# Seven dot products a weighed tile in place of a gate pass between two mixtures of experts

**Trace summary.** One profiled execution on the slowest core, in us unless ns is written; L12 is line 12 of the kernel. 1 busy time (PEld: TensorE's weight loads), 2 busy tenths in 40 slices (PEclk: granted clock), 3 DMA queues, 4 the chain that ended last, 5 costly groups with the idle time before them and its releaser, 6 DMA issues. The chain is left out here.

```text
span 1137.5 us, 29741 instructions
## 1 busy us (share of the span) xinstructions
PE 1083.8 (95%) x7969; PEld 875.7 (77%) x7970; DVE 641.5 (56%) x1348; ACT 272.1 (24%) x528; POOL 333.5 (29%) x486
## 2 busy tenths in 40 slices
PE   5988888999999999999999999989999999999997
PEld 4767676888888888888888888856678888877786
DVE  2778696463553643634636446317886236666863
ACT  3556311121212121212121212115211221112112
POOL 2004443332232322323323323220133223333332
PEclk9999899999999999999999999999999999999999
DMA  8999937786775875866858666559287547777973
GB/s 318 327 382 357 324 118 202 208 246 182 213 213 139 218 207 145 246 174 179 235 151 228 198 154 197 139 132 241 83 263 233 183 137 214 239 233 233 292 230 109
DMA packets 126990, 242.33 MB, mean 213 GB/s; under 512 B 17454, under 2 KB 70878, under 8 KB 126960
## 3 DMA queue, kind: packets, MB, share of 16 engines
q1 hardware_dynamic: 48608, 108.84, 29.3%
q10 hardware_dynamic: 61728, 90.25, 24.7%
q0 software_dynamic: 16624, 42.88, 17.1%
HBM read 165.97 MB, written 76.73 MB: 213 GB/s over the span
## 5 line engine op out<-in xcount | busy, mean ns | idle before, releaser
L1632 PE MATMUL moe_ps_h<-weights,moe_x_hi 128*128 (+1 forms) x640 | 251.4, 393 | 4.0 <-DVE moe_h_turned L1741 2.1
L1632 PE MATMUL moe_ps_y<-weights,moe_h_hi 128*128 (+1 forms) x616 | 247.5, 402 | 6.3 <-issue 3.9
L1633 PE MATMUL moe_ps_h<-weights,moe_x_hi 128*128 (+1 forms) x640 | 249.6, 390 | 0.0
L1633 PE MATMUL moe_ps_y<-weights,moe_h_hi 128*128 (+1 forms) x616 | 240.4, 390 | 0.0
L1750 DVE SCALAR_TENSOR_TENSOR moe_h_lo<-moe_h_moved,moe_h_hi 128x256 fp32r<-128x256 f32 x308 | 110.3, 421 | 227.5 <-ACT moe_h_hi L1712 227.4
L1637 PE MATMUL moe_ps_h<-weights,moe_x_lo 128*128 (+1 forms) x640 | 171.5, 390 | 0.1
L1712 ACT ACTIVATE moe_h_hi<-moe_h_moved 128x1024 fp32r<-128x1024 f32 x77 | 81.7, 1062 | 365.1 <-PE moe_ps_y L1637 294.2
L150 DVE TENSOR_TENSOR weights<-stage,weights (+1 forms) x128 | 156.7, 1225 | 19.7 <-DVE weights L144 19.7
L1637 PE MATMUL moe_ps_y<-weights,moe_h_lo 128*128 (+1 forms) x616 | 152.1, 389 | 0.0
L1632 PEld LDWEIGHTS moe_ps_h<-weights,moe_x_hi 128*128 128x128 f32 x640 | 120.6, 188 | 34.7 <-issue 7.8
L1741 DVE STREAM_TRANSPOSE moe_h_turned<-moe_ps_h 128x512 f32<-128x512 f32 x160 | 107.5, 699 | 58.1 <-issue 33.4
(11 more groups left out here) (273 smaller groups left out, 887.9 us busy)
## 6 DMA issues: line engine op xcount, KB each, us to landing
stage<-in_w SPq DMA_DIRECT2D x128, 512.0 KB, 4.6
h_d<-moe_h_turned ACTq DMA_DIRECT2D x80, 512.0 KB, 3.1
moe_h_moved<-h_d ACTq DMA_DIRECT2D x320, 128.0 KB
v_sb<-in_v SPq DMA_DIRECT2D x24, 520.0 KB, 5.7
k_sb<-in_k SPq DMA_DIRECT2D x24, 368.0 KB, 5.7
x_d<-zero SPq DMA_DIRECT2D x27, 260.0 KB, 5.8
q_sb<-in_q SPq DMA_DIRECT2D x24, 256.0 KB, 4.5
x_d<-x_sb ACTq DMA_DIRECT2D x24, 256.0 KB, 5.6
```

What stands on the lines that cost most here:

```text
L1632: pe.matmul(out, a_hi, b_hi, start=(i == 0), stop=False)
L1633: pe.matmul(out, a_hi, b_lo, start=False, stop=False)
```

**Timings so far.**

| what | value |
|---|---|
| time, median of 3 runs | 1143.39 us (1141.33 to 1145.56) |
| the profiled execution | 1139.21 us, span 1137.5 us |
| TensorE (PE) busy | 1083.8 us, 95% |
| VectorE (DVE) busy | 641.5 us, 56% |
| ScalarE busy | 272.1 us, 24% |
| 420 to 500 us: TensorE and VectorE busy | 80.00 and 38.59 of 80 us |
| turn of h (L1741, 128x512) | x160, mean 699 ns |
| high part of a piece of weights (L144) | x124, mean 689 ns |
| low part of a piece of weights (L150) | x128, mean 1225 ns |
| low part of x (L1730, 128x512 out of PSUM) | x82, mean 671 ns |
| indirect scatter of the first mixture (L1611) | x51, mean 1635 ns |

**Computes.**

```python
def _moe2_ref(x, w_gate, w1, w2) -> np.ndarray:
    N, D = x.shape                                  # 3072, 512
    E = w_gate.shape[1]                             # 8
    logits = x @ w_gate
    expert_idx = np.argmax(logits, axis=1)
    logits_shift = logits - logits.max(-1, keepdims=True)
    probs = np.exp(logits_shift)
    probs /= probs.sum(-1, keepdims=True) + 1e-09
    gate_w = probs[np.arange(N), expert_idx]
    out = np.zeros((N, D), dtype=np.float32)
    for e in range(E):
        mask = expert_idx == e
        if not mask.any():
            continue
        xe = x[mask]
        h = np.maximum(xe @ w1[e], 0.0)             # 512 -> 1024
        ye = h @ w2[e]                              # 1024 -> 512
        out[mask] = gate_w[mask, None] * ye
    return out.astype(np.float32)

def reference(**kwargs):
    ...
    x = np.ascontiguousarray(attn_out.transpose(0, 2, 1, 3)).reshape(B * S, H * D)
    x = _moe_ref(x=x, **moe_kwargs)
    return _moe2_ref(x=x, **moe2_kwargs)
```

**Patch.** The gate pass over x2 is taken out, with its loads, turns, splits and products. Instead VectorE makes, for every weighed tile of the first mixture, seven dots of its 128 rows with the gate's columns 0 to 6, each less column 7 (the eighth logit is then zero for every token). They are written to the tail of the row, behind its 512 elements, and the adding scatter carries them along, so that the sums of the two experts' logits stand in memory beside x2. ScalarE writes the weighed tile to a buffer of its own, `weighed`, and copies it to `y` when the scatter before has landed; GpSimd scatters it when the dots are done, and a gather is issued behind the scatter. After the last scatter ScalarE's queue loads the logits. The differences of the gate's columns are made once on GpSimd, go through memory, and are broadcast to all partitions. Four low parts of weights of the second mixture are moved ahead of the choice of experts, and the order of the small steps between the mixtures is changed. Idle products that hold TensorE's clock are changed in number.

```diff
+    def load_logits(self, act, b):
+
+        lo, hi = AT2[b], AT2[b] + COUNT2[b]
+        rows = self.x2_d[(lo + 1) * P:(hi + 1) * P, DM:DM + E].rearrange("(t p) e -> p t e", p=P)
+        act.dma_start(self.lg[:, lo:hi, :], rows).then_inc(self.sem(f"g_lg{b}"), 16)
...
             x.load_first(sp, NSTAGE - 1)
+            sp.wait_ge(sem("place_done"), 3)
+            x.load_cols(sp, gate_d)
             x.load_rest(sp)
 
-            sp.wait_ge(sem("x2_whole"), 1)
-            for u in range(UNITS):
-                g.load(sp, u)
...
             x.gather(pool, EARLY)
-            x.scatter(pool, 0)
-            m = x.tiles(pool)
+            m = x.tiles_but_two(pool)
             pool.wait_ge(s("xt_done"), EARLY + 1)
             x.keep_gate(pool, EARLY)
             x.gather(pool, EARLY + 1)
-            x.pool_loop(pool, 1, m)
+            pool.wait_ge(s("xt_done"), EARLY + 2)
+            x.keep_gate(pool, EARLY + 1)
+            x.add_rows(pool, 0)
+            x.gather(pool, EARLY + 2)
+            x.free_row(pool, 0)
+            x.add_loop(pool, 1, m)
             pool.sem_inc(sem("x2_whole"), 1)
...
-            pe.wait_ge(sem("g_w"), 2)
-            g.keep_busy(pe, 10, 1)
-            for u in range(-3, UNITS - 4):
-                g.transposes(pe, u + 3)
-                if u < -1:
-                    g.keep_busy(pe, 1, 1)
-                if u >= 0:
-                    g.product(pe, u)
-                if u >= 2 and (u - 2) % DC == DC - 1:
-                    g.back(pe, (u - 2) // DC)
-            g.transposes(pe, UNITS - 1)
-            g.keep_busy(pe, 1, 1)
+            g.keep_busy(pe, 21, 0)
             g.ranks(pe, 0)
-            g.keep_busy(pe, 1, 1)
-            g.back(pe, 4)
-            g.product(pe, UNITS - 4)
-            g.keep_busy(pe, 3)
+            g.keep_busy(pe, 4)
             for i in range(3):
                 pe.wait_ge(sem("g_hot"), i + 1)
                 g.early_places(pe, i * 4, i * 4 + 4)
             pe.wait_ge(sem("g_hot_pool"), 1)
             pe.wait_ge(sem("g_hot"), 4)
             g.early_places(pe, 12, 16).then_inc(sem("g_placed"), 1)
-            g.keep_busy(pe, 2)
-            g.product(pe, UNITS - 3)
-            g.product(pe, UNITS - 2)
-            g.product(pe, UNITS - 1)
-            g.keep_busy(pe, 1, cols=256)
-            g.back(pe, 5)
-            g.keep_busy(pe, 1)
+            g.keep_busy(pe, 6)
+            g.ranks(pe, 1)
+            g.keep_busy(pe, 3)
             pe.wait_ge(sem("g_place_read"), 1)
             z.x_transposes(pe, 0)
-            g.ranks(pe, 1)
+            g.keep_busy(pe, 2)
+            z.first_product(pe, 0)
+            z.x_transposes(pe, 1, second=True)
             pe.wait_ge(sem("g_hot"), 5)
             g.places(pe, 0, COUNT2[0])
-            z.first_product(pe, 0)
-            z.x_transposes(pe, 1, second=True)
             pe.wait_ge(sem("g_hot"), 6)
             g.places(pe, COUNT2[0], NT).then_inc(sem("g_placed"), 1)
-            g.keep_busy(pe, 4)
             z.first_product(pe, 1)
             g.keep_busy(pe, 2)
             z.second_product(pe, 0)
...
+            x.hand_over(act, 0)
             x.high_x(act, 3)
             act.wait_ge(sem("tabled"), 1)
             m = x.tiles(act)
             x.scalar_loop(act, 2, m)
 
-            for u in range(UNITS - 2):
-                g.high(act, u)
-                if u >= 7 and (u - 7) % DC == 0:
-                    g.copy_lt(act, (u - 7) // DC)
-            g.exp(act, 0)
-            g.high(act, UNITS - 2)
-            g.high(act, UNITS - 1)
-            g.copy_lt(act, 4)
-            g.copy_lt(act, 5)
             for j in range(NSTAGE):
                 act.wait_ge(sem(f"stage_in{j}"), (E + 1) * (16 * NCHUNK // NSTAGE) + 16)
                 act.activation(weights[:, 2 * NCHUNK + j, :], stage[:, j, :], ACT.Copy).then_inc(sem("w_high"), 1)
+            act.wait_ge(sem("x2_whole"), 1)
+            g.load_logits(act, 0)
+            g.load_logits(act, 1)
+            g.exp(act, 0)
+            g.exp(act, 1)
             z.high_x(act, 0)
-            g.exp(act, 1)
             z.high_x(act, 1)
             z.park(act, 0)
             z.fetch(act, 0)
...
-            for u in range(UNITS - 4):
-                g.low(dve, u)
-                if u >= 8 and (u - 8) % DC == 0:
-                    g.copy_logits(dve, (u - 8) // DC)
-            g.copy_logits(dve, 3)
+            for j in range(NSTAGE):
+                early_low(j)
             g.choose(dve, step, 0)
-            g.low(dve, UNITS - 4)
             g.probs(dve, step, 0)
             g.slots(dve, step, 0)
             step(g.hot_early(dve))
@@ -1340,20 +1248,15 @@
             step(dve.tensor_copy(g.first_places[:, :], g.ps_early))
             dve.sem_inc(sem("g_place_read"), 1)
             g.rows(dve, step, g.first_places[:, :], z.routes.early[:, :], z.routes.early_out[:, :])
-            for u in range(UNITS - 3, UNITS):
-                g.low(dve, u)
-            g.copy_logits(dve, 4)
             step(dve.scalar_tensor_tensor(out=g.late[:, :], in0=g.total[:, 0:1], scalar=float(EARLY2 * P),
                                           in1=g.total[:, 0:1], op0=ALU.max, op1=ALU.subtract))
-            g.hot_places(dve, 0, 10)
-            g.copy_logits(dve, 5)
             g.choose(dve, step, 1)
-            g.hot_places(dve, 10, COUNT2[0]).then_inc(sem("g_hot"), 1)
+            g.hot_places(dve, 0, COUNT2[0]).then_inc(sem("g_hot"), 1)
+            g.probs(dve, step, 1)
+            g.slots(dve, step, 1)
             z.low_x(dve, 0)
-            g.slots(dve, step, 1)
             g.hot_rows(dve, COUNT2[0], NT)
             g.hot_places(dve, COUNT2[0], NT).then_inc(sem("g_hot"), 1)
-            g.probs(dve, step, 1)
             z.turn(dve, 0)
             z.low_x(dve, 1)
             place_table(dve, c, tt, step, total, g.total, g.late, z.routes, tables2)
@@ -1362,15 +1265,11 @@
             g.rows(dve, step, g.sum[:, :], z.routes.row[:, :], z.routes.out[:, :])
             dve.wait_ge(sem("g_rows"), 2)
             dve.sem_inc(sem("routed2"), 1)
-            early_low(0)
             z.low_h(dve, 0)
             z.turn(dve, 1)
-            early_low(1)
             piece_tables(dve, tt, step, z.routes, tables2, 4, E * NCHUNK, NSTAGE, sem("tabled2"))
             m = z.tiles(dve)
             z.low_x(dve, 2)
-            early_low(2)
-            early_low(3)
             z.vector_loop(dve, 1, m)
...
+    def load_cols(self, sp, rows):
+
+        sp.wait_ge(self.sem("gate_out"), 16)
+        for to, frm in ((self.cols_wide, rows[0:LOGITS - 1, :]), (self.cols_rest, rows[LOGITS - 1:LOGITS, :])):
+            sp.dma_start(to[:, :, :], frm.unsqueeze(0).to_broadcast([P, *frm.shape]))\
+              .then_inc(self.sem("cols_in"), 16)
+
+    def dots_done(self, t):
+
+        return t * LOGITS + 3 * LOGITS
+
+    def dots(self, dve, t, end=False, last=False):
+
+        s = self.s
+        frm = self.xg_b if end else self.y if last else self.weighed
+        row = self.xg_b if end else self.y
+        dve.wait_ge(s("y_ready"), t + 2)
+        if isinstance(t, int) and t == 0:
+            dve.wait_ge(self.sem("cols_in"), 32)
+            dve.wait_ge(self.sem("y_tail"), 2)
+        elif not end:
+            dve.wait_ge(s("y_free"), t if last else t + 1)
+        for e in range(LOGITS):
+            dve.wait_ge(s("dotted"), t * LOGITS + (2 * LOGITS + e - 2))
+            dve.scalar_tensor_tensor(out=self.ps_unused[3 if e == LOGITS - 1 else e % 3][:, :], in0=frm[:, 0:DM],
+                                     scalar=1.0, in1=self.cols[e], op0=ALU.mult, op1=ALU.mult,
+                                     accum_out=row[:, DM + e:DM + e + 1]).then_inc(s("dotted"), 1)
+
+    def idle_products(self, pe, t):
+
+        pe.wait_ge(self.s("turned"), t * 2 + 2)
+        pe.matmul(self.ps_h[:, 1, :].rearrange("p (a n) -> p a n", a=4), self.ident[:, :],
+                  self.ident[:, :].unsqueeze(1).to_broadcast([P, 4, P]), start=True, stop=True)
...
+    def add_rows(self, pool, t, end=False, last=False):
+
+        s = self.s
+        y, to_row = self.xg_b if end else self.y, self.to_row_end if end else self.to_row
+        row = self.row_of(pool, t, self.routes.early_out, self.routes.out)
+        pool.tensor_copy(to_row[:, :], row).then_inc(s("to_row"), 1)
+
+        pool.wait_ge(s("to_row"), t + 1)
+        if end or last:
+            pool.wait_ge(s("scattered"), t * 16)
+            pool.wait_ge(s("y_ready"), t + 2)
         else:
-            d = pool.indirect_dma_start(self.y_rows, at, y[:, 0:DM], None, bounds_check=N - 1,
-                                        oob_is_err=False)
-        d.then_inc(s("scattered_last" if last and not self.add else "scattered"), 16)
+            pool.wait_ge(s("handed"), t + 2)
+        pool.wait_ge(s("dotted"), self.dots_done(t))
+        pool.nop(nofuse=True)
+        at = bass.IndirectOffsetOnAxis(ap=to_row[:, 0:1].bitcast(U32), axis=0)
```

(104 more changed lines are left out.)

98 lines of the change are left out of this document (41 added, 57 removed).

**Effect.** The edit cost 8.8% of the run time.

The kernel takes 1243.93 us after the change (median of 4 runs, 1241.88 to 1248.42) against 1144.47 us for the kernel before on the same chip: a ratio of 1.0876, 95% interval 1.0834 to 1.0917, which is slower. The profiled execution has a span of 1242.2 us.

A forecast was written before the change was run, and what follows sets the result against it. The prediction took TensorE, never resting in the first mixture, as the bound, with VectorE costing only through missed deadlines. 1143 + 45 for stalls - 20 for the gate pass, a little off for overlap, gave 1165 us, range 1130 to 1195.

The forecast's parts named there:

- That VectorE would become the limit, and at the turn of h: First mixture: two sets of dots ahead of the turn of h push it 5.2 to 8.8 us, past its deadline, stalling TensorE.
- The dots' own time, 4.4 us a tile: First mixture, VectorE: seven dots of 128x512 behind the low parts of h, estimated at 4.4 us a tile from the nearest rows.
- The price of a pair of tiles with four pieces of weights, 3 us: First mixture: TensorE stalls 1.7 to 5.3 us a pair; some 15 pairs at 3 us each add 45 us.
- the 1.8 us without work after the low part of h: VectorE's gap in the first mixture's tiles, 1.8 us, claimed to hide only a part of the dots.
- The room of the turn, put at 3.5 us: First mixture: the turn of h, due before the next first product, ends 3.5 us ahead of its deadline.
- the top of the forecast's own reckoning: First mixture: upper end, 5.3 us, of the predicted TensorE stall of 1.7 to 5.3 us a pair of tiles.
- The later scatter and the gather behind it may wait a little too: First mixture: scatter and following gather may wait a little at the same places as the turn; no size given.
- The gate pass, 20 us off: Between the mixtures: the gate pass goes, the choice starts near 769 instead of 786 us; 20 us subtracted.
- The strongest way to the other side: First mixture: dots fill the 1.8 us gap entirely, stalls come to 10 us, time 1131 us; faster was given 0.22.

**Why the prediction was right in direction and wrong in size.**

The main cause of the slowdown: seven dots on VectorE, put behind the low parts of h, stand ahead of the turn of h that TensorE's next first product waits for. Seven dots of 128x512 a tile put alone into the kernel before, with no other engine waiting for their sums, took 1260.6 us, a ratio of 1.103 (1.101 to 1.106), and lengthened 46 tiles of the first mixture from 519.2 to 626.1 us; the whole change made 619.5 us of them. Those dots were followed by 2.1 us without work, the ones of the change by 1.44 us, so they say a little too much. The change with VectorE no longer waiting for a scatter, and with the gather issued ahead of the scatter, still needed 606.9 us. So the dots themselves make an estimated 88 to 107 us there. The forecast was 1165 us with a range up to 1195 us; the change took 1243.9 us.

- **That VectorE would become the limit, and at the turn of h: right.** TensorE waited 30.4 us for the turn between 200 and 780 us after the change, and 66.1 us with the dots alone. Before, it did not wait for the turn there.
- **The dots' own time, 4.4 us a tile: right.** They took 4.65 us (0.65 us from one to the next). The Trainium skill ("VectorE: DVE Perf Modes", the section on the errata for SBUF sources) gives (N+151)/0.96 ns for a float32 addition of two tensors, 691 ns at 512 columns. A dot is another operation, a product of two tensors that is summed up as well; the first dot of a tile took 0.70 us in the trace, close to that.
- **The price of a pair of tiles with four pieces of weights, 3 us: the step that failed.** It was taken from the middle of 1.7 to 5.3 us, on the thought that the 1.8 us without work after the low part of h would hide part of the dots. They hid little: 1.44 us without work still stood behind the dots, and from the low part of h to the next work it became 7.44 us in place of 3.24. That is 4.2 us a tile and 8.4 us a pair. The room of the turn, put at 3.5 us, is 3.3 us in the trace of the kernel before (397.41 to 400.75), so the turn came an estimated 5.1 us too late a pair. The 46 tiles lost 100 us over some 15 pairs, 6.7 us each; even 5.3 us, the top of the forecast's own reckoning, would have made only 80 us.
- **The clock was left out of the sum.** A wait of 4.2 us for the turn was followed by 5.3 us at a granted clock of 0.50 (the 1.2 GHz level), an estimated 2.7 us more. It was not so behind every wait: one of 2.53 us was followed by full clock, and one of only 1.93 us by half clock again. With the dots alone the granted clock over 200 to 780 us was 0.94, after the change 0.96, before 1.00; 4% of 580 us is an estimated 23 us in the change, 1.5 us a pair. The Trainium skill ("TensorE: Matmul & The Clock Gate", "What's actually happening") says that the array's clock is halved when it has been idle and has just the two levels. The trace agrees: 0.50 behind that wait and 1.00 in the loop of the kernel before. So a stall forecast needs a second term, for the half speed that can follow the wait.
- **"The later scatter and the gather behind it may wait a little too": right, but it was more than a little, and it hid.** TensorE waited 21.3 us for gathers. With the dots cut to 64 columns the loop got back only 27 of its 100 us, as the gather became the limit (38.9 us of waits); with the dots' tails written to a buffer that no scatter reads and the gather issued ahead of the scatter as well, it got back 61 us. With full dots the same two edits got back only 12.6 us. Two limits lie over each other, and taking away either one shows the other.
- **The gate pass, 20 us off: the first step right, the sum too large.** The choice of experts started 16.4 us after the last weighing in place of 32.6 us, 16.2 us sooner (the forecast had 17, though the last scatter went out 5.5 us later behind the weighing and not 3). But 2.1 us were lost ahead of the last weighing and 5.0 us behind the choice (356.2 us to the end in place of 351.2), so that from the last conversion of x to the end the kernel was 9.1 us shorter. One place of loss shows: the first turn of x of the second mixture came 7.5 us after the issue of its gather in place of 3.7 us (896.95 to 904.47, and 797.55 to 801.22). The rows had landed after 3.6 us, but TensorE was still at idle products that the change puts ahead of the turn (from 901.81 us on).
- **The start of the first mixture was not in the sum.** The eighth tile was converted 13.6 us later than before. The broadcast of the gate's columns, 1.8 MB, went out 3.7 us ahead of a gather that then landed after 7.8 us in place of 4.2 us, and TensorE waited 5.7 us for it in place of 1.2 us. The dots have a share too: put alone into the kernel before they brought the eighth conversion from 216.8 to 226.2 us at full length, and to 214.5 us at 64 columns. But with the whole change it came at 229.2 us or later with short dots as well, so something beside the dots suffices for most of the delay. It was not taken apart further.

The sum with measured terms: 13.6 + 100.3 - 9.1 = +104.8 us of span, of which the forecast had 45 - 20.

Place and size of the dots were told apart in the kernel before. Put behind the turn and the low part of x, the same dots cost 59 us in place of 117. At 64 columns, an eighth of the work, and in the old place they cost 37.5 us: VectorE stood idle for some 3 us behind them. The strongest way to the other side that was named, that the gap would swallow the dots and the stalls come to 10 us, is refuted by this run with short dots too, in which the dots were busy for only 1.3 us a tile. Short dots in the new place were not run, so the two savings, of 58 and 80 us, can't be added.

**What to carry to other kernels.**

An engine at 56% of the span can have too little room at one place: ask, for the tile with the most work in it, how long before its deadline each result comes that the bottleneck waits for, and put new work behind that result and not ahead of it. That halved the cost here and did not end it. Price a stall of TensorE as the wait and, where the granted clock falls, the time at half clock after it as well (0.94 to 0.96 over the loop here). Idle time that the trace puts down to "issue" is not free room, as it moves behind the new work; and when a change brings more than one new wait, shortening one of them alone says little.

**What was not expected of the hardware.**

- Seven small operations of VectorE (128x64, 0.18 us apart, 1.34 us in all), each with a wait on a count that is worked out from the loop's register, were followed by 2.98 us without work before the next pieces, and full ones by 1.44 us. From the low part of h to the next work the tile lost 2.6 us with an eighth of the columns and 4.2 us with all. Whether the waits, the reads of the table or the branches make it was not tried.
- The sum of a dot is written by an operation of its own in the trace (DVE_READ_ACCUMULATOR, 0.14 us), which overlaps the next dot.
- To issue a gather ahead of an adding scatter cost 42 us (1285.7 against 1243.9 us) while VectorE waited for that scatter to land, and nothing when it did not (1224.3 against 1230.6 us).
- TensorE's granted clock fell to 0.50 behind a wait of only 1.93 us (ended at 428.87 us, short dots alone), and stayed at 1.00 behind one of 2.53 us (ended at 442.66 us, dots moved).
